# Decays one step ahead, a first step shared between engines, and both evictions of turned keys in front of the gate

## What was changed

- In steps 0 to 5 `first` reads its keys from a part of X that is still free; so the decays of step 0 no longer wait for `first` of step 0, and the decays of step s + 1 are issued in places 6 and 7 of step s, with the low parts of weights (`fill_lo`) filled between them. The loads of w of the next step are issued in places 3 and 5, not 6 and 7.
- In step 0, VectorE makes half of the bonus operands; the updates go to other PSUM banks (`acc_ps`, `h_last`); so the own-chunk products follow the updates in place 6 and don't wait for the sums; one half of the packing of outputs is issued from ScalarE's queue, as soon as group 0 is evicted.
- In place 5 both evictions of turned keys come before the gated tile's write.
- In the last tile the matmuls on the high part come first, and VectorE evicts one of the last three sums.

```diff
+        def first_keys(s, x):
+
+            free = TOK - S
+            if (s + 1) * SEG <= free:
+                return X, KT * TOK, x * TOK + free
+            return rkwd, WID, decay_at(x)
...
+        def updates_at(s, x, g):
+
+            if s:
+                return att_ps[x][:, g]
+            return h_last[:] if x and g else acc_ps[:, 2 * x + g]
...
             def pack(s):
-                sp.wait_ge(s_yeven, 3 * (s + 1))
+                sp.wait_ge(s_yeven, 3 * (s + 1) if s else 1)
                 sp.wait_ge(s_yodd, 6 * s + 2)
-                for half in range(2):
+
+                for half in range(2 if s else 1):
...
                             load_k(s + 1, 0)
+                            load_w(s + 1, 0)
                         elif i == 4:
                             load_r(s + 1, 1)
                         elif i == 5:
                             load_k(s + 1, 1)
-                        elif i == 6:
-                            load_w(s + 1, 0)
-                        elif i == 7:
                             load_w(s + 1, 1)
...
+                    if t < NB2 - 1:
+                        sp.wait_ge(s_ev, KT * (NB1 + t) + k + 1)
+                    elif k == 1:
+                        sp.wait_ge(s_middle, 1)
+                    else:
+                        sp.wait_ge(s_ev, KT * (NB1 + t) + k // 2 + 1)
...
-                pool.wait_ge(s_slot[x], NSLOT * s + 1)
+                if first_keys(s, x)[0] is rkwd:
+                    pool.wait_ge(s_slot[x], NSLOT * s + 1)
...
+            for x in range(2):
+                decays(0, x)
             for s in range(NSTEP):
+                fills = (((0,), (), (1,)), (range(2, 8), (8,), (9,)), (range(10, NF1), (), ()))[s] if s < 3 else ((), (), ())
                 for x in range(2):
-                    decays(s, x)
-                for n in (range(2), range(2, 10), range(10, NF1))[s] if s < 3 else ():
+                    for n in fills[x]:
+                        fill_lo(n)
+                    if s + 1 < NSTEP:
+                        decays(s + 1, x)
+                for n in fills[2]:
...
-                pe.wait_ge(s_bonus[x], 3 * (s + 1))
+                r_at, e_at = place_of(s, x), EVEN_R + x
+                keys, row, k_at = first_keys(s, x)
+                pe.wait_ge(s_bonus[x], 5 * (s + 1))
...
-                            last = nc.tensor.matmul(att_ps[x][head(h), g, c * D:(c + 1) * D],
+                            last = nc.tensor.matmul(updates_at(s, x, g)[head(h), c * D:(c + 1) * D],
...
             def own_chunks(s, x):
                 v_at = place_of(s, x) + 2 * S
-                pe.wait_ge(s_sum[x], sums_before(s + 1))
+                if s:
+                    pe.wait_ge(s_sum[x], sums_before(s + 1))
...
+                order = [(k, p) for k in range(KT) for p in range(len(PASSES))]
+                if n == NALL - 1:
+                    order.sort(key=lambda kp: (PASSES[kp[1]][1], kp))
+                else:
+                    pe.wait_ge(s_glo, n + 1)
+                for k, p in order:
+                    wp, gp = PASSES[p]
+                    if f == 0 and t and p == 0:
                         pe.wait_ge(s_ev, KT * (t - 1) + k + 1)
-                    for p, (wp, gp) in enumerate(PASSES):
-                        last = nc.tensor.matmul(acc_ps[:, k, 0:w], weights(second, f, wp, at + k * P),
-                                                G[buffer(n)][:, gp, 0:w], start=(f == 0 and p == 0),
-                                                stop=(f == nf - 1 and p == 2))
-                    if n == NALL - 1:
+                    if n == NALL - 1 and gp:
+                        pe.wait_ge(s_glo, n + 1)
+                    done = p == (1 if n == NALL - 1 else 2)
+                    last = nc.tensor.matmul(acc_ps[:, k, 0:w], weights(second, f, wp, at + k * P),
+                                            G[buffer(n)][:, gp, 0:w], start=(f == 0 and p == 0),
+                                            stop=(f == nf - 1 and done))
+                    if n == NALL - 1 and done:
...
-                    else:
+                    if i == (7 if s else 6):
                         for x in range(2):
...
+            dve.wait_ge(s_u, 16)
             for x in range(2):
+                r_at, e_at = place_of(0, x), EVEN_R + x
+                keys, row, k_at = first_keys(0, x)
                 dve.wait_ge(s_rk[x], 32)
-                nc.vector.tensor_copy(AP(rkwd, decay_at(x), [[WID, P], [2, S // 2]]),
-                                      AP(rkwd, place_of(0, x) + S, [[WID, P], [2, S // 2]])).then_inc(s_bonus[x], 1)
+                nc.vector.tensor_copy(AP(keys, k_at, [[row, P], [2, S // 2]]),
+                                      AP(rkwd, r_at + S, [[WID, P], [2, S // 2]])).then_inc(s_bonus[x], 1)
+                u, n = u_sb[:, 2 * x + 1:2 * x + 2], SEG
+                nc.vector.tensor_scalar(AP(rkwd, e_at + n, [[WID, P], [2, n // 2]]), AP(rkwd, r_at + n, [[WID, P], [2, n // 2]]),
+                                        u, None, ALU.mult).then_inc(s_bonus[x], 1)
...
+                nc.vector.tensor_scalar(AP(keys, k_at + n + 1, [[row, P], [2, n // 2]]),
+                                        AP(rkwd, r_at + S + n + 1, [[WID, P], [2, n // 2]]),
+                                        u, None, ALU.mult).then_inc(s_bonus[x], 1)
...
+            dve.wait_ge(s_last, 2)
+            nc.vector.tensor_copy(X[:, 1, TOK - TB:TOK], acc_ps[:, 1, 0:TB]).then_inc(s_middle, 1)
...
-                for a in range(2):
+                for a in range(2 if s else 1):
                     j, at = 2 * x + a, a * SEG
-                    dst = AP(rkwd, e_at + at, [[WID, P], [k_at + 1 - e_at, 2], [2, SEG // 2]])
-                    src = AP(rkwd, r_at + at, [[WID, P], [S + 1, 2], [2, SEG // 2]])
-                    nc.scalar.activation(dst, src, ACT.Copy, scale=u_sb[:, j:j + 1]).then_inc(s_bonus[x], 1)
+                    for dst, src in ((AP(rkwd, e_at + at, [[WID, P], [2, SEG // 2]]), r_at + at),
+                                     (AP(keys, k_at + at + 1, [[row, P], [2, SEG // 2]]), r_at + S + at + 1)):
+                        nc.scalar.activation(dst, AP(rkwd, src, [[WID, P], [2, SEG // 2]]), ACT.Copy,
+                                             scale=u_sb[:, j:j + 1]).then_inc(s_bonus[x], 1)
...
                 if i == TOP:
-                    take_turned(s, 0)
+                    for x in range(2):
+                        take_turned(s, x)
                     if n is not None:
                         gate_hi(n)
-                    take_turned(s, 1)
                 elif i == 7:
                     if s and s + 1 < NSTEP:
                         bonus(s + 1, 1)
-                    for x in range(2):
-                        take_y(s, x)
+                    take_y(s, 0)
+                    if s == 0:
+                        act.wait_ge(s_yeven, 1)
+                        act.wait_ge(s_yodd, 2)
+                        act.dma_start(X[112:128, :, 0:SEG], Y3[64:112, :]).then_inc(s_pack, 16)
+                    take_y(s, 1)
```

More of the change, by code:

```diff
@@ L149, in build @@
         s_last = sem("last_sum_done")
+        s_middle = sem("middle_last_sum_taken")
         def block_of(n):
@@ L328, in _ @@
                 for k in range(KT):
-                    sp.wait_ge(s_ev, KT * (NB1 + t) + k + 1)
+                    if t < NB2 - 1:
[4 more added lines that the diff above has]
+                        sp.wait_ge(s_ev, KT * (NB1 + t) + k // 2 + 1)
                     sp.dma_start(out_d[:, k, t * TB:(t + 1) * TB], X[:, k, t * TB:(t + 1) * TB]).then_inc(s_out, 16)
@@ L373, in first @@
             def first(s, x):
-                r_at, k_at, e_at = place_of(s, x), decay_at(x), EVEN_R + x
-                pe.wait_ge(s_bonus[x], 3 * (s + 1))
+                r_at, e_at = place_of(s, x), EVEN_R + x
+                keys, row, k_at = first_keys(s, x)
+                pe.wait_ge(s_bonus[x], 5 * (s + 1))
                 if s:
@@ L385, in first @@
                             last = nc.tensor.matmul(att_ps[x][half(g), h, c * C:(c + 1) * C],
-                                                    cols(head(h), k_at + at, C), queries, start=True, stop=True)
+                                                    AP(keys, HP * h * row + k_at + at, [[row, D], [1, C]]), queries,
+                                                    start=True, stop=True)
                 last.then_inc(s_slot[x], 1)
@@ L416, in updates @@
                 pe.wait_ge(s_taken[x], NTAKEN * s + UPDATE)
+                if s == 0:
+                    pe.wait_ge(s_clear, 4)
                 pe.wait_ge(s_v[(2 * s + x) % 4], 16 * uses(s))
@@ L492, in project @@
                 pe.wait_ge(s_ghi, n + 1)
-                pe.wait_ge(s_glo, n + 1)
                 at = (2 if second else 1) * DM
-                for k in range(KT):
-                    if f == 0 and t:
-                        pe.wait_ge(s_ev, KT * (t - 1) + k + 1)
```

(39 more changed lines are left out.)

## What the kernel has to compute

```python
for t in range(S):                       # B, H, S, D = 4, 8, 768, 48
    cur = einsum('bhd,bhe->bhde', u[None] * kt, vt)
    y[:, :, t] = einsum('bhd,bhde->bhe', rt, state + cur)
    state = wt[:, :, :, None] * state + einsum('bhd,bhe->bhde', kt, vt)
x = y.transpose(0, 2, 1, 3).reshape(B * S, H * D)
h = x @ w_in                             # 384 x 2048
x = (h * clip(h + 3, 0, 6) / 6) @ w_out  # 2048 x 384
out = ((x @ w_a) * (x @ w_b)) @ moe2_w_out    # 384 x 1536, twice, and 1536 x 384
```

## Baseline

| what | before |
|---|---|
| median of 3 runs | 1010.49 us (1010.38 to 1012.16) |
| the profiled execution | 1009.18 us, span 1007.3 us |
| TensorE matmul busy | 977.8 us (97%) |
| VectorE busy | 452.1 us (45%) |
| ScalarE busy | 358.9 us (36%) |
| GpSimd busy | 141.2 us (14%) |
| chain that ended last | TensorE 87%, VectorE 5%, ScalarE 3%, issue 2%, DMA 1%, GpSimd 1% |
| mean granted clock | 0.997 of full speed |

### One profiled run, no edit

One profiled execution on the slowest core, in us unless ns is written; L12 is line 12 of the kernel. 1 busy time (PEld: TensorE's weight loads), 2 busy tenths in 40 slices (PEclk: granted clock), 3 DMA queues, 4 the chain that ended last, 5 costly groups with the idle time before them and its releaser, 6 DMA issues.

```text
span 1007.3 us, 24608 instructions
## 1 busy us (share of the span) xinstructions
PE 977.8 (97%) x10904; PEld 842.1 (84%) x10904; DVE 452.1 (45%) x795; ACT 358.9 (36%) x658; POOL 141.2 (14%) x213
## 2 busy tenths in 40 slices
PE   5799999999999999999999999999999999999998
PEld 4688898887878788889999888888888888888886
DVE  6778786876767643333435222222232222222221
ACT  1554634444353444333446422221222221221212
POOL 2459322020202002000006510000000000000000
PEclk9899999999999999999999999999999999999999
DMA  5572231322221010000013200000000000000000
GB/s 199 163 240 84 66 103 57 96 87 66 71 65 40 4 53 1 1 1 1 1 48 119 70 0 1 32 1 1 32 1 1 32 0 1 32 1 1 32 1 31
DMA packets 17544, 46.16 MB, mean 46 GB/s; under 512 B 2336, under 2 KB 3360, under 8 KB 17440
## 3 DMA queue, kind: packets, MB, share of 16 engines
q1 hardware_dynamic: 17152, 44.21, 13.4%
q10 hardware_dynamic: 288, 0.40, 0.1%
HBM read 38.70 MB, written 4.72 MB: 43 GB/s over the span
## 4 chain that ended last, share of the span: by engine, by line
PE 87%; DVE 5%; ACT 3%; issue 2%; DMA 1%; POOL 1%; SPq 0%; ACTq 0%; DVEq 0%; POOLq 0%
PE h_ps L483 47%; PE acc_ps L499 32%; PE att_ps L400 3%; DVE rkwd L573 2%; DVE A L559 2%; PE att_ps L434 1%; ACT G L776 1%; PE att_ps L410 1%; PE att_ps L450 1%; PE att_ps L385 1%; POOL rkwd L350 1%; PE att_ps L422 1%; ACT A L699 1%; DMA rkwd<-rkw_in 0%; ACT A L708 0%
## 5 line engine op out<-in xcount | busy, mean ns | idle before, releaser
L483 PE MATMUL h_ps<-XH,W_rest 128*128 128x512 f32 x720 | 231.4, 389 | 0.0
L499 PE MATMUL acc_ps<-G,W 128*128 128x384 f32 (+1 forms) x1008 | 217.6, 360 | 0.0
L483 PE MATMUL h_ps<-XH,W 128*128 128x384 f32 (+1 forms) x672 | 208.3, 369 | 0.0
L499 PEld LDWEIGHTS acc_ps<-G,W 128*128 128x128 f32 x1008 | 181.0, 188 | 17.3
L622 DVE TENSOR_TENSOR G<-act,G 128x512 fp32r<-128x512 f32 (+1 forms) x184 | 124.6, 677 | 157.0 <-ACT G L776 156.9
L776 ACT ACTIVATE G<-act 128x512 fp32r<-128x512 f32 (+1 forms) x184 | 109.4, 595 | 197.2 <-PE acc_ps L499 100.1
L617 DVE TENSOR_TENSOR act<-act,h_ps 128x512 f32<-128x512 f32 x72 | 49.5, 688 | 282.2 <-ACT act L765 282.2
L483 PEld LDWEIGHTS h_ps<-XH,W_rest 128*128 128x128 f32 x720 | 135.1, 188 | 28.1
L765 ACT ACTIVATE act<-h_ps 128x512 f32<-128x512 f32 x72 | 43.1, 598 | 278.0 <-PE h_ps L483 278.0
L483 PE MATMUL h_ps<-X_lo,W_rest 128*128 128x512 f32 x360 | 140.0, 389 | 0.0
L483 PEld LDWEIGHTS h_ps<-XH,W 128*128 128x128 f32 x672 | 124.6, 189 | 14.0
(11 more groups left out here) (51 smaller groups left out, 655.7 us busy)
## 6 DMA issues: line engine op xcount, KB each, us to landing
rkwd<-rkw_in SPq DMA_DIRECT2D x47, 384.0 KB, 3.2
rkwd<-v_in SPq DMA_DIRECT2D x16, 384.0 KB, 2.9
W_raw<-w_in SPq DMA_DIRECT2D x16, 384.0 KB, 4.8
W_rest_raw<-w_in SPq DMA_DIRECT2D x10, 576.0 KB, 3.7
out<-X SPq DMA_DIRECT2D x18, 256.0 KB, 2.2
X<-Y SPq DMA_DIRECT2D x16, 72.0 KB, 2.7
W_first_raw<-w_in SPq DMA_DIRECT2D x2, 576.0 KB, 4.2
rkwd<-rkw_in ACTq DMA_DIRECT2D x1, 384.0 KB, 4.9
```

What stands on the lines that cost most here:

```text
L483: last = nc.tensor.matmul(h_ps[i][:, 0:w], weights(second, f, wp, half * DM + k * P), X_lo[:, k, STARTS[t]:STARTS[t] + w] if xp else XH[:, ...
L499: last = nc.tensor.matmul(acc_ps[:, k, 0:w], weights(second, f, wp, at + k * P), G[buffer(n)][:, gp, 0:w], start=(f == 0 and p == 0), stop ...
```

## Expected

TensorE was taken to bound the kernel from step 1 on, with no wait hidden in step 0. The terms 4.0 + 2.8 + 0.4 + 0.3 = 7.5 us, off 1010.5 us, gave 1003.0 us, range 1000.3 to 1006.3 us.

## Measured

The edit saved 0.75% of the run time.

| | before | after |
|---|---|---|
| median | 1010.43 us (1010.21 to 1012.16, 4 runs) | 1004.0 us (1001.54 to 1004.17, 4 runs) |
| ratio to before | | 0.9925 (95% interval 0.9909 to 0.9940) |
| the profiled execution, its span | 1009.18 us, 1007.3 us | 1003.96 us, 1002.2 us |
| TensorE matmul busy | 977.8 us | 976.5 us |

The kernel became faster by 6.4 us by the medians, by 7.6 us by the ratio (0.0075 of 1010.4 us). The two profiled executions are only 5.1 us apart in their spans; 4.8 us of them come from steps 2 to 7 and 0.3 us from the start, and why that is less is told with the second profile of the kernel before.

What follows compares the result with a forecast made beforehand.

Steps and rivals of the forecast that it cites:

- the order of the two evictions of turned keys: Place 5: both evictions run beside the projection, gated tile's write no later; all 4.0 us of TensorE's waits in 7 places go.
- Step 0 and the small rest: Step 0's shortened chain, 2.8 us, the end of the kernel, 0.4 us, and a remaining 0.3 us.
- The own-chunk products ahead of the sums: Step 0: second group's own chunks and first group's products behind them run before its sums end, not after: 1.5 us.
- Bonus operands shared with VectorE: Step 0: halves shared between ScalarE and VectorE let the first scores start about 0.4 us sooner.
- Earlier decays: Step 0: a raise's 0.91 us wait for decays goes, 0.9 us; elsewhere at most a few tenths.
- each microsecond taken off its chain shortens the whole: Step 0, before TensorE bounds the kernel: nothing hides a wait, so its savings count in full, together 2.8 us.
- The end of the kernel: Last tile: the 0.9 us wait for the low part goes, but three stores follow each other closely; 0.4 us counted.
- The feared way: Decays in places 6 and 7 stretch sums by half, TensorE waits in seven steps: 14 us lost, 1017 us; slower: chance 0.03.

## Review

### Why the prediction was right, and which of its terms were not

The kernel took 1004.0 us where 1003.0 us were forecast, and 1010.43 us before. The gain is 6.4 us by the medians and 7.6 us by the ratio, 7.5 us were forecast. That the sum came so near is partly luck: one term was too small by 1.5 us, others were too large by about 0.9 us.

**The main cause is the order of the two evictions of turned keys on ScalarE.** Before, the second eviction stood behind the gated tile's write, which waits for TensorE's projection, and TensorE then waited for that eviction: 4.0 us in seven places. With this order alone changed the kernel took 1006.53 us (ratio 0.9939, 0.9923 to 0.9956); with it alone put back in the changed kernel it took 1009.14 us. The mechanism was forecast as it is, with no later write of the gated tile.

**That term was priced too low.** The forecast counted the 4.0 us of waits. The trace shows the updates of the seven mixed steps at 14.1 us before and 8.6 us after, 5.5 us less. A wait in the midst of a row of short matmuls costs more than its idle time: 48 updates, a wait of 0.63 us and 48 more took 2.08 us until the next tile began, the same 96 in one piece 1.22 us. That is 0.86 us for a wait of 0.63 us. The rest stands in the busy time: two rows of 48 take 0.76 us each, 1.52 us, and one row of 96 takes 1.29 us. One of these matmuls takes 0.2 us from its start to its end, while 96 of them start within 1.2 us; so at the end of each row TensorE counts as busy for 0.2 us in which no further one starts. The weight loads' own wait at this place, in the kernel before, was already nearer the price than the 4.0 us that the forecast took:

```profile
PEld att_ps L422 <- ACT rkwd L716: 4.9, 7, 0.8
```

**Step 0 and the small rest were forecast at 3.5 us, and are worth 2.6 us (1.5 to 3.6).** That is what is left of the gain with the evictions' order put back. There are eight profiles: two of the kernel before, one of the kernel after, and one each of the kernel before with the evictions' order changed and of the kernel after with one part changed back (the evictions' order, the own-chunk products, the decays) or moved (bonus operands of step 1 made earlier). Of the parts:

- The own-chunk products ahead of the sums were forecast at 1.5 us. With them put back the kernel took 1005.75 us, 1.3 to 1.75 us more, but the intervals of the two kernels overlap. The profiles part more clearly: from the first transpose of turned keys in step 0 to the first scores of step 1 it is 9.89 to 10.79 us in the four that have the move, and 11.35 to 12.68 us in the four that don't, some of it clock.
- Bonus operands shared with VectorE (0.4 us): from ScalarE's first piece to the first scores it is 0.9 us in the five profiles that share them, and 1.2 us in the three that don't, so this term was nearly right. In the first two profiles it can't be seen (the first scores began at 7.41 us, before at 7.43 us), because the load in front ended 0.3 us later in the kernel after (ScalarE began at 6.50 us, before at 6.20 us). Pieces of half the size start 0.40 us apart, not half of the former 0.56 us (2.24 us for four).
- Earlier decays (0.9 us in step 0, 0.3 us later on): the wait of 0.91 us is gone, but a raise beside the decays is still stretched to 1.48 us, only an earlier one. From the first scores to the first transpose of turned keys in step 0 it is 21.0 to 21.9 us in the profiles with earlier decays and 21.3 to 22.4 us in those without, 0.45 us apart by the means. With the decays of the later steps put back into their own step the kernel took 1003.41 us, no loss in the time.
- The forecast's reason for all of step 0, that each microsecond taken off its chain shortens the whole, did not hold in full. At the first scores of step 1 the three profiles with the former step 0 stand at 40.91, 41.84 and 42.26 us, the four with the whole of the new one at 38.19 to 39.39 us: 2.85 us sooner by the means, where 2.8 us were forecast. At the first tile of step 2 the same profiles stand at 90.47 to 92.99 us and at 89.88 to 92.23 us: 1.4 us by the means, about 0.3 us of it (an estimate from 0.74 us a place) from the evictions' order in step 1, and the ranges overlap. In between, the operands of the other group came from ScalarE late (in the kernel after at 42.6 us), and the granted clock of TensorE fell to half for a part of the stretch: its mean from 36 to 72 us was 0.91 in the first profile of the kernel before, 0.86 in that of the kernel after. A second profile of the kernel before had 0.76 there and began step 2 at 92.99 us, the first at 90.47 us. So the start varies by 2.5 us from execution to execution with one and the same program, as much as all the step-0 parts are worth together.

**The end of the kernel was forecast at 0.4 us and gave nothing.** Before:

```profile
1000.38 0.63 ACT L776 ACTIVATE G<-act 128x512 fp32r<-128x512 f32 x1 [0.76 <-DVE act L617]
...
1001.88 2.32 PE L499 MATMUL acc_ps<-G,W_rest 128*128 128x512 f32 x9 [0.85 <-DVE G L622]
1002.85 1.99 ACT L785 ACTIVATE X<-acc_ps 128x512 f32<-128x512 f32 x3 [1.84 <-PE acc_ps L499]
1003.48 1.72 SPq L330 DMA_DIRECT2D out<-X  x3
```

After:

```profile
995.24 0.63 ACT L834 ACTIVATE G<-act 128x512 fp32r<-128x512 f32 x1 [0.75 <-DVE act L656]
...
997.85 1.08 ACT L844 ACTIVATE X<-acc_ps 128x512 f32<-128x512 f32 x2 [1.98 <-PE acc_ps L538]
998.07 0.69 DVE L724 COPY X<-acc_ps 128x512 f32<-128x512 f32 x1 [1.48 <-PE acc_ps L538]
998.47 1.31 SPq L348 DMA_DIRECT2D out<-X  x3
```

From the last gated tile's write to the end of the span it is 6.9 us before (1007.3 - 1000.38) and 7.0 us after (1002.2 - 995.24). TensorE's wait is gone and the last eviction is sooner, but all three sums now end together: the first store is issued 3.2 us after that write, before 3.1 us, and from the first store's issue to the end it is 3.7 us, before 3.8 us. The order that saves the wait makes the first sum's store no earlier. In all eight profiles the stretch from that write to the end is 6.9 or 7.0 us.

**The feared way did not come.** The forecast's way to a slower kernel was that decays beside the sums stretch the sums by half, in seven steps. Decays run beside sums in steps 0, 3 and 4 of the kernel after alone: in steps 1 and 2 GpSimd begins them only behind the sums, and those of steps 6 and 7 still wait for their own step's first scores. In step 3 (and alike in step 4):

```profile
159.53 5.87 POOL L369 TENSOR_TENSOR rkwd<-rkwd 128x384 f32<-128x384 f32 x12 [32.96 <-DVE rkwd L629]
159.65 1.48 DVE L629 SCALAR_TENSOR_TENSOR rkwd<-rkwd,att_ps 128x48 f32<-128x48 f32 x8
```

The same row of eight took 1.49 us in step 3 of the kernel before (from 160.40 us), with no decays beside it. So the sums are not stretched, and TensorE waits for none of them after step 0.

What stays open is how the 2.6 us of the other parts divide, as each is of the size by which the start varies, and how much of the start's variation is the clock and how much the loads.

### What to carry to other kernels

In an engine's fixed order, an instruction that waits for another engine delays all that stands behind it: put what that other engine will need next in front of it, if it has its input already. Price a wait between short matmuls by the time from the first of them to the next work, with the wait and without it, not by the idle time alone. A lead won in an idle start counts only at the point from which the bounding engine never waits again, and there several profiles are needed, since the start itself varies.

### What the runs showed of the hardware that was not expected

**The clock fell at the seam from the idle start to the dense work, for another length in each run.** The granted clock was 1.00 until 40 us in the kernel before, and 0.50 from 44 to 48 us, when TensorE had been busy for 2.66 and 2.41 us of the two stretches of 4 us in front (with 2.33 us from 16 to 20 us it had stayed at 1.00). Over 36 to 72 us the eight profiles show means of 0.76 to 0.91, with two of one program at the ends of that range. The Trainium skill, "TensorE: Matmul & The Clock Gate", section "What's actually happening", says that TensorE's clock is held at half by default and that activity releases it, with no level between; the trace agrees on the two levels (1.00 and 0.50). Nine matmuls of 384 columns show the price: with the bonus operands of step 1 made ahead of the output's evictions, the tile from 52.12 to 55.00 us took 2.9 us, most of it at the lower level (0.50 from 53 to 55 us); in the kernel after, the tile from 58.47 to 60.14 us took 1.7 us at the upper one.

**TensorE can stand still where a further 256 of its instructions begin.** Counted in the trace as all of TensorE's instructions (matmuls, weight loads and the semaphore instructions between them), gaps without a releaser lie behind the first 705, 961 and 1729 in both kernels, and behind the first 1473 in the kernel after: 256 apart, or multiples of it. A packet of 16 KB on the instruction queue ends 1.2 to 1.5 us before TensorE goes on: at 37.89 us before 39.20 us in the kernel after, at 39.11 us before 40.41 us in the kernel before; it is so in the seven of the eight profiles that have a gap behind the 1729th. Behind the 1729th the gap was 0.65 us before and 1.91 us after, which fits TensorE's coming there sooner than its instructions. That the packet is the cause is read from these times and was not tried by itself.
